# Turning token rows by DMA regrouping and VectorE's 32x32 transpose in place of TensorE in a fused attention and expert kernel

### What is the reference?

```python
# q, k, v: (4, 8, 576, 64);  E = 8
scores = scale * q @ k^T
scores = where(scores >= max(scores) - tau, scores, -1e9)
x = softmax(scores) @ v                       # as (2304, 512)
noisy = x @ w_gate + log1p(exp(x @ w_noise)) * noise      # (2304, 8)
top2, top2_w = the two largest of a row, and their softmax
for e in range(E):                            # w1: (8, 512, 1024), w2: (8, 1024, 512)
    out[rows of e] += weight * (relu(x[rows of e] @ w1[e]) @ w2[e])
h = out @ w_in                                # (512, 2048)
g = maximum(h, 0) + alpha * minimum(h, 0)
return g @ w_out                              # (2048, 512)
```

### Which lines change?

All rows of experts 0 and 1 and the first three tiles of the last layers are turned by TensorE as before. The other 45 tiles (five for each of experts 2 to 7, 15 of the 18 of the last layers) take another way: SyncE's queue writes the gathered or mixed tile to DRAM (`spill`), reads it back in four transfers so that each group of 32 partitions holds one fourth of the columns of all 128 rows (`regroup`), and VectorE transposes the 32x32 blocks of it (`shuffle_tile`) in SBUF. Columns are dealt to the four chunks by fours, so the rows of `w1` and `w_in` are laid out to match, and the transposes left on TensorE read columns four apart. Gathers are issued earlier, VectorE mixes a tile five steps ahead, and in phase `ml` a tile is turned three steps later.

```diff
+    turn_dram = nc.dram_tensor("rows_to_turn", (PT, P, DM), F32, kind="Internal").ap()
...
-        TURN_AT = {"ex": (1, 3, 5), "ml": (5, 7, 9)}
+        TURN_AT = {"ex": (1, 3, 5), "ml": (8, 10, 12)}
+        BY_TENSOR = {"ex": 2 * PT, "ml": UT[0]}
+        G = 4
+        MIX_AHEAD = 5
...
+        def by_tensor(ph, tau):
+
+            return isinstance(tau, int) and tau < BY_TENSOR["ex" if ph is ex else "ml"]
+
+        def regroupings(ph, tau, t):
+
+            if ph is ex:
+                return (tau - t - 2 * PT) // PT + 1
+            return (tau - t) // PT + E - 2 + (t >= UT[0])
+
+        def shuffles(ph, tau):
+
+            return tau + 1 - BY_TENSOR["ex"] if ph is ex else (E - 2) * PT + tau + 1 - BY_TENSOR["ml"]
+
+        def chunk_columns(rows, cc):
+
+            return rows.rearrange("p (d c) -> p c d", c=C)[:, cc, :]
+
         def turned_tile(ph, tau, t):
+
+            if not by_tensor(ph, tau):
+                return rows_in[:, t, :].rearrange("p (c n) -> p c n", c=C)
...
+            def spill(t):
+
+                sp.dma_start(turn_dram[t], rows_in[:, t, :]).then_inc(spilled, 16)
+
+            def regroup(t):
+
+                for g in range(G):
+                    sp.dma_start(rows_2[g * P // G:(g + 1) * P // G, t, :].rearrange("p (b n) -> p b n", b=G),
+                                 turn_dram[t].rearrange("(b r) (g n) -> g r b n", b=G, g=G)[g]).then_inc(regrouped[t], 16)
...
+                    if j == 3:
+                        for t in range(UT[0]):
+                            sp.wait_ge(ex["gathered"][t], (e + 1) * 16)
+                            spill(t)
+                        sp.wait_ge(spilled, (e - 2) * PT * 16 + UT[0] * 16)
+                        regroup(0)
+                        regroup(1)
+                    if j == 4:
+                        regroup(2)
+                for t in range(UT[0], PT):
+                    sp.wait_ge(ex["gathered"][t], (e + 1) * 16)
+                    spill(t)
+                sp.wait_ge(spilled, (e - 1) * PT * 16)
+                for t in range(UT[0], PT):
+                    regroup(t)
...
+            def turn_mixed(n):
+
+                sp.wait_ge(ml["mixed"], n + 1)
+                spill(n % PT)
+                sp.wait_ge(spilled, ((E - 2) * PT + n - UT[0] + 1) * 16)
+                regroup(n % PT)
+
             for j in range(NCH):
                 load_chunk(j, w_out[j * 2 * P:j * 2 * P + 2 * P, :].rearrange("(f p) d -> p f d", p=P), E * NCH)
+                if j in (4, 5):
+                    turn_mixed(UT[0] + j - 4)
+            for n in range(PT, TOK):
+                turn_mixed(n)
...
-                    mm = pe.transpose(turned_tile(ph, tau, t)[:, cc, :], rows_in[:, t, cc * P:cc * P + P], ident[:, :])
+                    mm = pe.transpose(turned_tile(ph, tau, t)[:, cc, :], chunk_columns(rows_in[:, t, :], cc), ident[:, :])
...
-                        turn_tile(ph, tau, t)
+                        if by_tensor(ph, tau):
+                            turn_tile(ph, tau, t)
...
-                act.wait_ge(ph["turned"], tau + 1)
+                if by_tensor(ph, tau):
+                    act.wait_ge(ph["turned"], tau + 1)
+                else:
+                    act.wait_ge(shuffled, shuffles(ph, tau))
...
+            def shuffle_tile(ph, tau, t):
+
+                dve.wait_ge(regrouped[t], regroupings(ph, tau, t) * 16 * G)
+                dve.transpose(rows_in[:, t, :].rearrange("p (c b r) -> p b c r", c=C, b=G),
+                              rows_2[:, t, :].rearrange("p (b d c) -> p b c d", c=C, b=G)).then_inc(shuffled, 1)
...
-                        for tau, t in to_turn(ph, i, c + 1, nw, fs, tiles, last):
+                        for tau, t in to_turn(ph, i, c + MIX_AHEAD, nw, fs, tiles, last):
                             mix_tile(tau, t)
+                    for tau, t in to_turn(ph, i, c + 1, nw, fs, tiles, last):
+                        if not by_tensor(ph, tau):
+                            shuffle_tile(ph, tau, t)
...
-                wait(pool, ex["turned"], tau - PT + 1)
+                wait(pool, ex["x_lo"], tau - PT + 1)
...
-                    if j == (NCH // 2 - 1 if e else 0) and e + 1 < E:
+                    if j == 0 and e + 1 < E:
                         for t in range(UT[0]):
                             gather_x(e + 1, t)
-                if e + 1 < E:
-                    for t in range(UT[0], PT):
-                        gather_x(e + 1, t)
+                    if j == (1 if e else NCH - 1) and e + 1 < E:
+                        for t in range(UT[0], PT):
+                            gather_x(e + 1, t)
...
+                    if j == (1 if e else NCH - 1) and e + 1 < E:
+                        for t in range(UT[0], PT):
+                            gather_x(e + 1, t)
...
-                wait(pool, ml["turned"], tau - PT + 1)
+                wait(pool, ml["x_lo"], tau - PT + 1)
...
+    by_four = lambda a: a.reshape(a.shape[:-2] + (128, 4, a.shape[-1])).swapaxes(-3, -2).reshape(a.shape)
+    laid["moe_w1"] = by_four(inputs["moe_w1"])
+    laid["moe2_w_in"] = by_four(inputs["moe2_w_in"])
```

More of the change, by code:

```diff
@@ L233, in build @@
         staged = [sem(f"staged{i}") for i in range(RING)]
+        spilled = sem("spilled")
+        regrouped = [sem(f"regrouped{i}") for i in range(PT)]
+        shuffled = sem("shuffled")
         ROUTE_CONSTS = 10
@@ L833, in general_pe @@
                         for cc in range(C):
-                            mm = pe.transpose(t_ps[:, cc, :], rows_in[:, 0, cc * P:cc * P + P], ident[:, :])
+                            mm = pe.transpose(t_ps[:, cc, :], chunk_columns(rows_in[:, 0, :], cc), ident[:, :])
                         mm.then_inc(plain_turned, 1)
@@ L1553, in _ @@
             pool.wait_ge(ex["stored"][0], 16 * E)
-            pool.wait_ge(ex["turned"], E * PT - UT[1])
+            pool.wait_ge(ex["x_lo"], E * PT - UT[1])
             for tau in range(EARLY):
@@ L1564, in _ @@
                 pool.wait_ge(s, 16 * E)
-            pool.wait_ge(ex["turned"], E * PT)
+            pool.wait_ge(ex["x_lo"], E * PT)
             for tau in range(EARLY, TOK):
```

### What did one profiled run look like?

The page is one execution under the profiler, slowest core; times in us unless marked ns, Lnnn a source line. Parts: engine busy times, 40 slices in busy tenths (PEclk is TensorE's granted clock), DMA queues, the critical chain, the costliest instruction groups (busy, mean ns, idle before and its releaser), DMA issues.

```text
span 1276.3 us, 20214 instructions
## 1 busy us (share of the span) xinstructions
PE 1233.1 (97%) x7666; PEld 1128.8 (88%) x7666; DVE 624.1 (49%) x1254; ACT 531.0 (42%) x953; POOL 570.7 (45%) x411
## 2 busy tenths in 40 slices
PE   7999999999989999999999999999999999999998
PEld 6899999999868889999989998988999999899997
DVE  7888888888778112121212112125454536445443
ACT  6777787777752333233323334323221112112211
POOL 7999999999650635253343434444510101000000
PEclk8999999999989899999999999999999999999999
DMA  6545454544340433342434334353321102000000
GB/s 190 136 129 141 121 149 114 142 121 130 112 113 15 150 115 132 100 149 76 156 95 135 122 101 140 100 158 116 105 65 38 34 1 75 16 0 25 17 1 25
DMA packets 71408, 123.11 MB, mean 96 GB/s; under 512 B 11936, under 2 KB 30880, under 8 KB 71328
## 3 DMA queue, kind: packets, MB, share of 16 engines
q1 hardware_dynamic: 57856, 87.69, 24.0%
q0 software_dynamic: 6080, 19.93, 4.9%
q10 hardware_dynamic: 7392, 14.42, 3.0%
HBM read 82.43 MB, written 19.92 MB: 80 GB/s over the span
## 4 chain that ended last, share of the span: by engine, by line
PE 83%; POOL 6%; ACT 5%; DVE 3%; issue 2%; DMA 1%; ACTq 0%; DVEq 0%
PE h_ps L772 32%; PE y_ps L789 11%; PE y_ps L790 10%; PE y_ps L791 10%; PE o_acc L628 6%; POOL probs_lo L1476 3%; PE ring L579 2%; PE ring L592 2%; PE ring L580 2%; PE ring L593 2%; PE t_ps L750 2%; ACT probs_hi L888 1%; ACT qk_parts L896 1%; POOL region_a L1486 1%; ACT probs L880 1%
## 5 line engine op out<-in xcount | busy, mean ns | idle before, releaser
L772 PE MATMUL h_ps<-x_hi,region_a 128*128 128x384 f32 (+1 forms) x1408 | 338.8, 313 | 3.7 <-DVE x_lo L1368 3.7
L772 PEld LDWEIGHTS h_ps<-x_hi,region_a 128*128 128x128 f32 x1408 | 244.0, 189 | 9.4 <-DVE x_lo L1368 4.3
L1476 POOL TENSOR_TENSOR probs_lo<-probs,probs_hi 128x576 fp32r<-128x576 f32 x160 | 226.7, 1426 | 41.4 <-ACT probs_hi L888 41.2
L772 PE MATMUL h_ps<-x_lo,region_a 128*128 128x384 f32 (+1 forms) x704 | 218.7, 311 | 0.0
L1378 DVE SCALAR_TENSOR_TENSOR h_lo<-h_ps,h_hi 128x256 fp32r<-128x256 f32 (+1 forms) x128 | 62.6, 490 | 302.1 <-ACT h_hi L993 302.1
L996 ACT ACTIVATE h_hi<-act_out 128x384 fp32r<-128x384 f32 (+1 forms) x112 | 53.7, 480 | 305.9 <-DVE act_out L1389 305.9
L789 PE MATMUL y_ps<-region_b,h_hi 128*128 128x512 f32 x436 | 172.5, 396 | 1.5 <-DVE h_lo L1395 1.5
L791 PE MATMUL y_ps<-region_b,h_lo 128*128 128x512 f32 x436 | 170.8, 392 | 0.0
L790 PE MATMUL y_ps<-region_b,h_hi 128*128 128x512 f32 x436 | 170.8, 392 | 0.0
L1462 POOL TENSOR_TENSOR region_b<-stage,region_b 128x1024 fp32r<-128x1024 f32 x40 | 95.8, 2398 | 141.2 <-ACT region_b L869 141.1
L993 ACT ACTIVATE h_hi<-h_ps 128x256 fp32r<-128x256 f32 (+1 forms) x128 | 55.8, 437 | 237.7 <-PE h_ps L772 233.4
(11 more groups left out here) (241 smaller groups left out, 2408.2 us busy)
## 6 DMA issues: line engine op xcount, KB each, us to landing
stage<-in_moe_w SPq DMA_DIRECT2D x56, 512.0 KB, 3.7
qk_parts<-qk_parts SPq DMA_DIRECT2D x120, 160.0 KB, 2.5
qk_raw<-in_qk SPq DMA_DIRECT2D x32, 320.0 KB, 3.4
expert_rows<-rows_out ACTq DMA_DIRECT2D x8, 768.0 KB, 3.8
v_nat<-in_v SPq DMA_DIRECT2D x16, 320.0 KB, 3.3
early<-in_moe_w SPq DMA_DIRECT2D x16, 256.0 KB, 4.3
x_rows<-stage SPq DMA_DIRECT2D x16, 256.0 KB, 3.0
expert_rows<-rows_out ACTq DMA_DIRECT2D x8, 512.0 KB, 2.8
```

The costliest lines, as they stand in the source:

```text
L772: mm = pe.matmul(h_ps[:, c % 2, 0:width], wt, x[kind][:, cc, :], start=(n == 0), stop=(n == 3 * C - 1))
L1476: pool.tensor_tensor(probs_lo[:, m % 4, :], probs[:, m % 4, :], probs_hi[:, m % 4, :].bitcast(F32), ALU.subtract).then_inc(lo_done, 1)
```

### What were the times without the change?

| what | value |
|---|---|
| time, median of 3 | 1276.9 us (1274.41 to 1277.98) |
| span of the profiled execution | 1276.3 us |
| TensorE matmul busy | 1233.1 us, 97% |
| VectorE busy | 624.1 us, 49% |
| ScalarE busy | 531.0 us, 42% |
| GpSimd busy | 570.7 us, 45% |

### What did the forecast say?

The prediction took TensorE to set the time where the change acts. From 1276.9 us it took 19.8 for the removed transposes, added 0.5 for strided columns and 1 for late parts: 1258.6 us, between 1252 and 1270.

### Faster or slower?

Run time went down by 1.6%.

| | before | after |
|---|---|---|
| median | 1276.34 us (1274.41 to 1277.98) | 1256.3 us (1255.51 to 1256.56) |
| span of the profiled execution | 1276.3 us | 1254.6 us |
| mean granted TensorE clock of that execution | 0.990 | 0.997 |

The ratio is 0.9842, with a 95% interval of 0.9828 to 0.9856. The kernel became 20.0 us faster.

The account below looks back on a forecast made before the run.

Parts of the forecast that it names:

- TensorE set the time: From 480 us to the end, TensorE's costliest wait is a single one of 1.5 us, so each microsecond of its instructions counts.
- its four transposes for each of 45 tiles: On TensorE, removing them saves 0.44 us a tile by the matmuls' pitch, 19.8 us in all.
- The new way is hidden: Spill and regrouping take 7 to 9 us beside the path and cost nothing if they come in time.
- VectorE's transpose: On VectorE, the transpose of 128x512 takes near its subtraction of that size, 0.69 us.
- the tightest place: The last layers' two-tile unit: four steps of about 2.75 us, 11 us, between mixing and shuffling; the experts have more.
- late low parts: Two-tile units, where mix and shuffle share a step: a few tenths late; 1 us in all, with late regroupings.
- The strided columns of the 13 kept tiles: On TensorE, the 13 tiles it keeps load strided columns, allowed 0.5 us.
- late regroupings: Some regroupings come late; 1 us allowed in all, together with low parts a few tenths late.
- The way to a slower kernel: Rows 2 us too late hold VectorE and low parts; 45 tiles lose about 0.8 us each, about 1293 us; slower: 0.07.

### Why was the prediction right?

The prediction was 1258.6 us, between 1252 and 1270; the measured median was 1256.3 us, and 1258.7 us when the kernel was run again.

**TensorE set the time, and its four transposes for each of 45 tiles were the gain: right, and this is the main cause.** They had been priced at 0.44 us a tile from the pitch (the distance between the starts) of the matmuls around one turn, 19.8 us in all. When transposes of a constant were put back on TensorE for the 45 tiles, with the way through DRAM and VectorE still in use, the kernel took 1275.93 us against 1275.97 us of before. Set side by side, the traces gave 12.83 us for the 30 tiles of the experts and 6.56 us for the 15 of the last layers, 0.43 and 0.44 us a tile, 19.4 us together. The pitch was the right measure: the busy time of the four transposes, 0.60 us a tile, would have given 27 us, since neighbouring matmuls overlap.

**The new way is hidden: right.** With spill, regrouping and VectorE's transpose left out and the 45 tiles not turned at all, the kernel took 1258.25 us, no less than the kernel after. The way through DRAM was put at 7 to 9 us, with the last layers as the tightest place, where four steps, 11 us, hide it, and more room in the experts. In the last layers it took 5.3 to 6.7 us and ended at least 3.7 us before it was needed. In the experts it took 8.8 to 17.3 us, longer than estimated, and the closest one ended 2.1 us before it was needed: the tightest place was there, and the forecast had the order of the two wrong, at no cost. VectorE's transpose was put near 0.69 us, by a subtraction of the same size, and took 1.09 us: mis-sized by 0.4 us, 18 us in all, but VectorE has the room. In the step of a two-tile unit in which a mix and a transpose fall together, where late low parts were feared, no wait of TensorE's is in the trace.

The Trainium skill, in "VectorE: DVE Perf Modes", section "The three transpose paths", says that VectorE transposes only independent blocks of 32x32, and its rules for kernel authors advise TensorE for a transpose of 128x128 when the output may go to PSUM. The kernel does the regrouping for the first; no run here tries VectorE's transpose without it. On the second the measurement decides otherwise here: the slower way, 1.09 us of VectorE after 5.3 us and more of transfers, against 0.44 us, won 18 to 20 us, because it stands on engines that wait for TensorE.

**The small losses: right in sum, partly elsewhere.** The strided columns of the 13 kept tiles were put at 0.5 us. With all 58 tiles turned from strided columns the lead over before fell by 1.0 us over the turns of experts 2 to 7, 0.03 to 0.04 us a tile, so 13 tiles are 0.4 to 0.5 us. A further 1 us had been allowed for late low parts and late regroupings. Neither came. About as much was lost at the seam between experts and last layers, 1.58 us in one trace and 0.70 us in another; in the first, 0.9 us of it was TensorE waiting for the mix of the first tiles. That the sum came out is luck here. The mix was later because the store of an expert's rows, which its gathers wait for, landed 6.3 us after its issue in that trace and 5.6 us in the other, against 4.7 us in before. It is not the new way by itself: with the way left out the store took 5.6 us, and with the way in use and transposes put back 4.4 us, at a loss of 0.11 us. What sets the landing was not traced further.

**What the sum didn't have: the spread between executions.** The first medians differ by 20.0 us and the repeated ones by 18.0 us. What the traces show of the change is 19.4 us for the turns, less 0.7 to 1.6 us at the seam and about 0.4 us for strided columns before it, 17.4 to 18.3 us. The rest of the first figure was there before the first moved tile. At 466 us the two traces of after led that of before by 3.89 and 2.78 us; two runs with the same instructions up to there, with transposes put back and with the way left out, led by 1.81 and 0.35 us. Part of it is the granted clock between 360 and 440 us: 0.89 in before, 0.96 and 0.94 in the two of after, 0.96 with transposes put back, 0.89 with the way left out. It is not all of it, since 0.96 goes with 3.89 us and with 1.81 us. The first four executions of after had a mean clock of 0.996 to 0.997, four later ones 0.990 to 0.997, and 19 of before 0.991 to 0.997.

**The way to a slower kernel was real, but needed a shorter lead.** The prediction said that rows which come too late stop VectorE, and that the low parts stand behind it. With the mix in the step of the transpose, VectorE waited 92.5 us for 15 tiles, TensorE 67.5 us behind it, and the kernel took 1356.94 us in its one execution, more than the 1293 us of that forecast, since a lower clock added 28.9 us. With two steps of lead it took 1270.07 us.

### What carries over to other kernels?

Where one engine sets the time, work that it shares can go to a way that is much longer, if it ends before it is needed; price what is removed by the pitch of the neighbours in the timeline, not by busy time (here 0.44 us and not 0.60 us a tile), and check it by putting idle copies of the removed instructions back. Give the way more lead than its length in a quiet stretch: a way of 5.3 to 5.6 us with two steps of lead, 5.56 us, cost 11.4 us, since four of 15 tiles took 7.0 to 8.3 us, two of them beside gathers that freed buffers had started and two beside a transfer of instructions. With 11 us of lead TensorE had no such wait. An in-order engine that waits for such a transfer holds back everything behind it.

### What did the runs show of the hardware?

- Waits of TensorE can cost more than their length. With no lead of the mix it waited 67.5 us more for low parts, in 15 waits of 2.7 to 8.0 us, and the mean granted clock of the last layers fell from 1.00 to 0.92; the same 2172 matmuls were busy 28.9 us longer, and the run lay about 100 us above the kernel after. The Trainium skill, "TensorE: Matmul & The Clock Gate", section "Part 1: The HAM clock gate", states two levels of 1.2 and 2.4 GHz between which idle time and busy time switch; matmuls of 512 columns started 0.42 us apart after such a wait and 0.23 us apart at full clock, which agrees with the two levels.
- VectorE's transpose of 128x512 float32 as 32x32 blocks, with a strided input and output, took 1.09 us, against 0.69 us for a subtraction of that size.
- TensorE turned tiles from columns 16 bytes apart at almost the cost of adjacent ones: the weight load grew from 140 to 210 ns, and the tile by 0.03 to 0.04 us.
- A 256 KB spill in the last layers led to its regrouping 2.0 us after its issue in a quiet stretch, and 3.8 us after it beside two indirect gathers.
- One 16 KB packet on an instruction queue was enough to stretch such a spill from 2.0 us to 3.1 to 3.7 us: three times in the trace of after, twice in that with two steps of lead. An 8 KB one beside a spill (983.89 us in after) left it at 2.0 us.
- A store of 768 KB landed 4.4 to 6.7 us after its issue, at the same place, the start of the last layers, of eight traces.
